# Routed experts on one core: rows are gathered by a sorted list of row numbers, and the first expert's group takes in most of the sorting

## The diff under test

Attention writes each row tile to DRAM as soon as it is there, with the row's token number behind it. Routing builds one-hot matrices of each row's place (its lane and its tile) and multiplies them with the row numbers and the gates, so that both come out in sorted order. The experts' stage then gathers the rows by these numbers straight into their sorted SBUF tiles, where they are multiplied by the sorted gates. The first expert's group begins when three tiles and three weight pieces are ready. Its steps take in three further tiles each until all 24 are done, and two weight pieces each, up to the second expert's last. A wait for all nine pieces at the start of a group becomes one for the first three, with a wait for each further one where it is used. Declarations of tiles and semaphores are cut from the diff.

```diff
+
+            def keep_rows(it):
+                sp.wait_ge(s_o, it.n + 1)
+                sp.dma_start(x_rows[P * it.n:P * it.n + P, :], xrows[:, it.n, :]).then_inc(s_kept, 16)
 
...
             def body(it):
                 keys, nxt, rows_of = it.after(SQUARE + B), it.after(B), it.after(KQ)
+                if it.n == 0:
+                    sp.wait_ge(s_tok, 3)
+                if it.n >= 1:
+                    keep_rows(it.after(-1))
                 if it.n >= 0 and nxt.exists():
...
             each_item(-SQUARE, body)
+            keep_rows(Item(0, NT - 1))
+            sp.wait_ge(s_kept, 16 * NT)
...
+            for f in range(2):
+                nc.gpsimd.iota(tok_id[CH * f:CH * f + CH].rearrange("p c b -> p (c b)"),
+                               pattern=[[P, NCH], [CH, 2], [2 * S, 2]], base=S * f, channel_multiplier=1).then_inc(s_tok, 1)
+                pool.wait_ge(s_tok, f + 1)
+            nc.gpsimd.tensor_copy(xrows[:, :, DM], tok_id[:].rearrange("p c b -> p (c b)")).then_inc(s_tok, 1)
...
-        before = sb("before", [P, P])
+        ones = sb("ones", [P, P], F16)
+        less_all = sb("less_all", [P, P], F16)
+        lane = sb("lane", [P, P])
+        number = sb("number", [P, NT])
+        number_i = sb("number_i", [P, NT], I32)
...
+        onehot = sb("onehot", [P, E_N, NT], F16)
         incl = sb("incl", [P, E_N, NT])
-        excl = sb("excl", [P, E_N, NT])
+        gate_u = sb("gate_u", [P, NT])
+        gate_16 = sb("gate_16", [P, 2, NT], F16)
+        at_lane = sb("at_lane", [P, NT, P], F16)
+        at_tile = sb("at_tile", [P, NT, NT], F16)
+        moved = sb("moved", [P, NT, 3, NT], F16)
+        pos_i = sb("pos_i", [P, 3, NT], I32)
...
+                return of.unsqueeze(2).to_broadcast([P, NT, NT])
+
+            pool.wait_ge(s_at, 1)
+            nc.gpsimd.tensor_tensor(moved[:, :, 0], at_tile[:], onto_tiles(number[:]), ALU.mult).then_inc(s_mn, 1)
+            pool.wait_ge(s_g16, 2)
+            for a in range(2):
+                nc.gpsimd.tensor_tensor(moved[:, :, 1 + a], at_tile[:], onto_tiles(gate_16[:, a]),
+                                        ALU.mult).then_inc(s_mg, 1)
...
-            onehot = work[:, 4].rearrange("p t e -> p (t e)")
-            nc.tensor.matmul(m_bank[0][:, 0:192], before[:], onehot, start=True, stop=True)
-            nc.tensor.matmul(m_bank[1][:, 0:192], ones[:], onehot, start=True, stop=True).then_inc(s_mp, 1)
+            pe.wait_ge(s_pool, 1)
+            counted = onehot[:].rearrange("p e t -> p (e t)")
+            nc.tensor.matmul(m_bank[0][:, 0:192], ones[:], counted, start=True, stop=True)
+            nc.tensor.matmul(m_bank[1][:, 0:192], less_all[:], counted, start=True, stop=True).then_inc(s_mp, 1)
+
+            pe.wait_ge(s_mn, 1)
+            for t in range(NT):
+                pe.wait_ge(s_al, t + 1)
+                last = nc.tensor.matmul(lt_bank[0][:, 0:NT], at_lane[:, t, :], moved[:, t, 0, :],
+                                        start=t == 0, stop=t == NT - 1)
+            last.then_inc(s_np, 1)
+            pe.wait_ge(s_mg, 2)
+            for t in range(NT):
+                last = nc.tensor.matmul(lt_bank[1][:, 0:2 * NT], at_lane[:, t, :],
+                                        moved[:, t, 1:3, :].rearrange("p a t -> p (a t)"), start=t == 0, stop=t == NT - 1)
+            last.then_inc(s_gp, 1)
...
-            nc.vector.tensor_tensor(work[:, 4], work[:, 5], over_e(mx[:, 1]), ALU.is_equal).then_inc(s_oh, 1)
+            nc.vector.tensor_tensor(onehot[:].rearrange("p e t -> p t e"), work[:, 5], over_e(mx[:, 1]),
+                                    ALU.is_equal).then_inc(s_oh, 1)
...
             dve.wait_ge(s_mp, 1)
-            link(nc.vector.tensor_copy(tot_et[:], m_bank[1][:, 0:192].rearrange("p (t e) -> p e t", e=E_N)))
-            link(nc.vector.tensor_tensor_scan(incl[:].rearrange("p e t -> p (e t)"),
-                                              tot_et[:].rearrange("p e t -> p (e t)"), zero192[:], 0.0,
-                                              ALU.add, ALU.add))
-            link(nc.vector.tensor_tensor(excl[:], incl[:], tot_et[:], ALU.subtract))
-            link(nc.vector.tensor_tensor(work[:, 6], m_bank[0][:, 0:192].rearrange("p (t e) -> p t e", e=E_N),
-                                         excl[:].rearrange("p e t -> p t e"), ALU.add))
-            link(nc.vector.tensor_tensor(work[:, 7], work[:, 6], work[:, 4], ALU.mult))
-            link(nc.vector.tensor_reduce(pos_f[:], work[:, 7], axis=AX.X, op=ALU.add))
-            nc.vector.tensor_copy(pos_i[:], pos_f[:])
-
-            link(nc.vector.tensor_tensor(cnt[:], incl[:, :, NT - 1], excl[:, :, 0], ALU.subtract))
+            link(nc.vector.tensor_tensor_scan(incl[:].rearrange("p e t -> p (e t)"), m_bank[0][:, 0:192],
+                                              zero192[:], 0.0, ALU.add, ALU.add))
+            link(nc.vector.tensor_tensor(work[:, 6].rearrange("p t e -> p (t e)"),
+                                         incl[:].rearrange("p e t -> p (e t)"), m_bank[1][:, 0:192], ALU.add))
+            link(nc.vector.tensor_tensor(work[:, 7].rearrange("p t e -> p (t e)"),
+                                         work[:, 6].rearrange("p t e -> p (t e)"),
+                                         onehot[:].rearrange("p e t -> p (e t)"), ALU.mult))
+            link(nc.vector.tensor_reduce(pos_f[:], work[:, 7].rearrange("p t e -> p (t e)")
+                                         .rearrange("p (e t) -> p t e", e=E_N), axis=AX.X, op=ALU.add))
+            link(nc.vector.tensor_copy(pos_i[:, 0], pos_f[:]))
+            nc.vector.tensor_scalar(pos_i[:, 2], pos_i[:, 0], 7, None, ALU.logical_shift_right).then_inc(s_pi, 1)
+            nc.vector.tensor_scalar(pos_i[:, 1], pos_i[:, 0], P - 1, None, ALU.bitwise_and).then_inc(s_pi, 1)
+            dve.wait_ge(s_pi, 2)
+            nc.vector.tensor_tensor(at_tile[:], lane[:, 0:NT].unsqueeze(1).to_broadcast([P, NT, NT]),
+                                    pos_i[:, 2].unsqueeze(2).to_broadcast([P, NT, NT]), ALU.is_equal).then_inc(s_at, 1)
+            link(nc.vector.tensor_copy(pos_f[:], pos_i[:, 1]))
+            for t in range(NT):
+                nc.vector.tensor_scalar(at_lane[:, t, :], lane[:], pos_f[:, t:t + 1], None, ALU.is_equal).then_inc(s_al, 1)
+            dve.wait_ge(s_g16, 1)
+            nc.vector.tensor_tensor(gate_16[:, 1], gate_u[:], gate_16[:, 0], ALU.subtract).then_inc(s_g16, 1)
+
+            link(nc.vector.memset(start[:], 0.0))
+            link(nc.vector.tensor_copy(start[:, 1:E_N], incl[:, 0:E_N - 1, NT - 1]))
+            link(nc.vector.tensor_tensor(cnt[:], incl[:, :, NT - 1], start[:], ALU.subtract))
...
-            link(nc.vector.tensor_copy(tiles[:, :, 2], excl[:, :, 0]))
...
+            link(nc.vector.tensor_copy(tiles[:, :, 2], start[:]))
+            dve.wait_ge(s_np, 1)
+            nc.vector.tensor_scalar(source[:], lt_bank[0][:, 0:NT], float(MID), None, ALU.add)
+            dve.wait_ge(s_gp, 1)
+            link(nc.vector.tensor_copy(gate_u[:], lt_bank[1][:, 0:NT]))
+            nc.vector.tensor_tensor(gate[:], gate_u[:], lt_bank[1][:, NT:2 * NT], ALU.add)
...
+        RING = 8
+        FIRST = 3
+        PER_STEP = 3
...
-        h_bank, y_bank, th_bank, ty_bank, sort_bank = bank[0:2], bank[2:5], bank[5:7], bank[7], bank[1:5]
...
+        def gated_by_scalar(t):
+            return t % 3 == 2
+
+        def sorted_in_step(m):
+            first = FIRST + PER_STEP * m
+            return range(min(first, NT), min(first + PER_STEP, NT))
+
+        def pieces_in_step(m):
+
+            first = 3 + 2 * m
+            return [divmod(k, NPC) for k in range(first, min(first + 2, 2 * NPC))]
...
             for j in range(NPC):
                 stage_piece(0, j, j >= NSLOT)
-            sp.wait_ge(s_sc, 16 * NT)
-            for t in range(0, NT, LOADED):
-                sp.dma_start(xrows[:, t:t + LOADED, :], x_sorted[P * t:P * (t + LOADED), :]
-                             .rearrange("(t p) w -> p t w", p=P)).then_inc(s_row[t // LOADED], 16)
             for e in range(1, E_N):
                 for j in range(NPC):
                     stage_piece(e, j, True)
...
             for t in range(NT):
-                pool.wait_ge(s_gated[t % 2], t // 2 + 1)
+                need(pool, s_row[t % RING], 16 * (t // RING))
                 nc.gpsimd.indirect_dma_start(
-                    out=x_sorted, out_offset=bass.IndirectOffsetOnAxis(ap=place[:, t:t + 1], axis=0),
-                    in_=xrows[:, t, :], in_offset=None).then_inc(s_sc, 16)
+                    out=xrows[:, t, :], out_offset=None,
+                    in_=x_rows, in_offset=bass.IndirectOffsetOnAxis(ap=source[:, t:t + 1], axis=0)).then_inc(s_row[t % RING], 16)
...
         def _(pe):
-            at = shares(pe)
-            for t in range(NT):
-                pe.wait_ge(s_row[t // LOADED], 16)
-                if t >= 4:
-                    pe.wait_ge(s_tl, t - 3)
+            def sort_tile(t):
```

(139 more changed lines are left out.)

21 lines of the change are left out of this document (12 added, 9 removed).

## What the kernel has to compute

```python
for t in range(S):   # attention: B=4, H=8, S=768, D=48; k_n is k divided by its norm
    y[:, :, t] = einsum('bhd,bhde->bhe', q[:, :, t], state)
    v_old = einsum('bhde,bhd->bhe', state, k_n[:, :, t])
    state = state + beta[:, :, t] * einsum('bhd,bhe->bhde', k_n[:, :, t], v[:, :, t] - v_old)
# rows: x of N=3072 rows, D=384 columns (all heads of one position side by side)
expert_idx = argmax(xn @ en.T / tau, axis=1)        # E=8 experts
gate_w = softmax(logits)[row, expert_idx]
for e in range(8):                                   # w1[e]: 384x1024, w2[e]: 1024x384
    mask = expert_idx == e
    out[mask] = gate_w[mask] * (relu(x[mask] @ w1[e]) @ w2[e])
# dense: w_in 384x2048, w_out 2048x384
h = x @ w_in
result = where(h > 0, h, exp(min(h, 0)) - 1) @ w_out
```

## The kernel as it stood

| what | value |
|---|---|
| median of 3 runs | 1015.26 us (1013.93 to 1017.53) |
| the profiled execution | span 1015.2 us |
| TensorE matmul busy | 892.6 us, 88% |
| VectorE busy | 565.0 us, 56% |
| ScalarE busy | 561.2 us, 55% |
| GpSimd busy | 240.1 us, 24% |
| attention's last copy into the rows | at 304.94 us, 0.48 us |
| a load of 192 KB, issue to landing | 2.5 us |
| a scatter, issue to landing | 3.7 us |
| 346 to 382 us | TensorE busy 0, granted clock 0.50, DMA share 0.68 |
| 382 to 402 us | TensorE busy 13.5 us, granted clock 0.73, DMA share 0.88 |
| 402 to 440 us | TensorE busy 36.8 us, granted clock 0.96, DMA share 0.43 |
| VectorE's low part of the hidden values in a step | 524 ns |

### Profiler output for the unedited kernel

One profiled execution on the slowest core, in us unless ns is written; L12 is line 12 of the kernel. 1 busy time (PEld: TensorE's weight loads), 2 busy tenths in 40 slices (PEclk: granted clock), 3 DMA queues, 4 the chain that ended last, 5 costly groups with the idle time before them and its releaser, 6 DMA issues. The chain is left out here.

```text
span 1015.2 us, 27398 instructions
## 1 busy us (share of the span) xinstructions
PE 892.6 (88%) x11523; PEld 606.0 (60%) x11523; DVE 565.0 (56%) x998; ACT 561.2 (55%) x1045; POOL 240.1 (24%) x291
## 2 busy tenths in 40 slices
PE   3798898989979206999999999999999999999995
PEld 3688787878865104666766676555555555555553
DVE  7677777777645625666555632544444444444442
ACT  3677677777736414666666643545454454544542
POOL 5476666656531271000000000001001010000101
PEclk9999999999998657999999999999999999999998
DMA  8144333432000267544544400000000000000000
GB/s 307 47 131 125 116 109 120 118 93 84 29 3 1 94 233 265 157 144 149 157 147 146 135 1 2 1 1 32 1 1 33 1 31 0 8 23 0 32 1 31
DMA packets 38108, 78.80 MB, mean 78 GB/s; under 512 B 3816, under 2 KB 26480, under 8 KB 38000
## 3 DMA queue, kind: packets, MB, share of 16 engines
q1 hardware_dynamic: 34928, 67.77, 21.3%
q0 software_dynamic: 3072, 9.45, 2.5%
HBM read 67.76 MB, written 9.45 MB: 76 GB/s over the span
## 5 line engine op out<-in xcount | busy, mean ns | idle before, releaser
L1411 PE MATMUL bankH<-rows_or_y,wd 128*128 128x512 f16 (+1 forms) x864 | 201.8, 379 | 1.7 <-PEq L1050 1.7
L1423 PE MATMUL bankO<-wd,gd_hi 128*128 128x384 f16 x768 | 187.4, 326 | 0.6
L1411 PEld LDWEIGHTS bankH<-rows_or_y,wd 128*128 128x128 f16 x864 | 84.5, 98 | 93.6 <-issue 1.8
L1423 PE MATMUL bankO<-wd,gd_lo 128*128 128x384 f16 x384 | 125.2, 326 | 0.0
L656 DVE CAST_PREDICATED merge<-pair_mask,bankA 128x512 f16<-128x512 uint16 x120 | 85.2, 710 | 51.6 <-PE bankA L378 51.1
L1423 PEld LDWEIGHTS bankO<-wd,gd_hi 128*128 128x128 f16 x768 | 74.6, 98 | 62.1 <-DVE gd_lo L1485 2.8
L1508 POOL DMA_INDIRECT out<-o_rows,dest x24 | 25.7, 1069 | 346.7 <-ACT o_rows L1462 290.4
L1478 DVE SCALAR_TENSOR_TENSOR gd<-hd_exp,hd 128x512 f32<-128x512 f32 x96 | 66.4, 692 | 66.8 <-ACT hd_exp L1448 66.8
L1485 DVE SCALAR_TENSOR_TENSOR gd_lo<-gd,gd_hi 128x512 f16<-128x512 f32 x96 | 66.4, 692 | 64.5 <-ACT gd_hi L1456 64.5
L1456 ACT ACTIVATE gd_hi<-gd 128x512 f16<-128x512 f32 x96 | 60.5, 630 | 69.0 <-DVE gd L1478 68.9
L1202 PE MATMUL bankM<-xs_t,we 128*128 x576 | 95.7, 316 | 1.6 <-DVE xs_t L1324 1.6
(11 more groups left out here) (199 smaller groups left out, 1634.5 us busy)
## 6 DMA issues: line engine op xcount, KB each, us to landing
kq_t<-in_kq_rows SPq DMA_DIRECT2D x24, 512.0 KB, 4.6
stage<-in_moe_w SPq DMA_DIRECT2D x24, 512.0 KB, 3.6
stage<-in_moe_w SPq DMA_DIRECT2D x32, 384.0 KB, 3.6
k_tok<-in_k_pad SPq DMA_DIRECT2D x24, 384.0 KB, 3.5
rows_or_y<-x_sorted SPq DMA_DIRECT2D x12, 385.0 KB, 6.9
k_norm<-in_k_tok SPq DMA_DIRECT2D x24, 192.0 KB, 2.5
v_in<-in_v_tok SPq DMA_DIRECT2D x24, 192.0 KB, 2.5
stage<-in_moe_w_in SPq DMA_DIRECT2D x8, 384.0 KB, 3.2
```

Of the source, the lines that this page charges most:

```text
L1411: last = nc.tensor.matmul(h_bank[f % 4][:, :], wd1[:, a, c, P * f:P * f + P], y_t[:, b, c, bass.ds(blk * NB, NB)], start=c == a == b == 0, ...
L1423: last = nc.tensor.matmul(o_bank[s][:, 0:DM], (g_lo if a else g_hi)[:, f % 4, P * s:P * s + P], wd2[:, b, f, :], start=f == a == b == 0, s ...
```

## A guess before measuring

No engine was taken as the bound, but a chain of stages: experts' stage near 358 instead of 346, first expert's group ending near 421 instead of 425.7, so 4 to 5 us gained: 1011 us, range 1001 to 1020.

## Measured

Change in run time: +0.91%.

The changed kernel takes 1026.44 us (median of 5 runs, 1022.29 to 1028.32), the kernel before on the same chip 1017.53 us (5 runs, 1013.93 to 1020.83). The ratio is 1.0091, with a 95% interval of 1.0066 to 1.0116: slower, by about 9 us. The profiled execution of the changed kernel is the quickest of its five and has a span of 1020.6 us; the profiled one of before spans 1015.2 us. So the two traces differ by 5.4 us, and some 3.5 us of the difference of the medians are not in them.

A forecast was written before the change was run, and what follows sets the result against it.

The forecast's parts named there:

- the effect of the stores on attention: Attention: the only charge for the stores was the last one's landing, about 2.7 us; no slowing of the loop was listed.
- a landing at the stage's end: End of attention: the stage now ends with a store's landing after its last copy, about 2.7 us by loads of the same size.
- the time from the start of the experts' stage to the first group: Experts' stage: first gather about 3.1 us on GpSimd, some 3.5 to land; three tiles ready near 371, from a start near 358.
- Routing was forecast to grow by 9 to 10 us: Routing: adds lane comparisons, two GpSimd products and two runs of 24 small matmuls, saves about 2 us of counting; net 9 to 10.
- The 24 lane comparisons: Routing: 24 added comparisons on VectorE, about 0.22 us each.
- The group: First expert's group: eight steps and the end come to 50 us, against 23 before, ending near 421.
- The step: First group: 5.2 us of VectorE work per step, about 6.3 us with waits in a loop with ScalarE and TensorE.
- The claim that most of an early start is given back inside the group: First expert: begins 31 us earlier, but its longer group gives most back, leaving 4 to 5 us gained.
- The rival that the prediction named: First group: TensorE stays at clock 0.5, weight pieces land late; 7.8 us steps, group end 433, 1022 us; slower overall had 0.25.

## Looking back

### Why the prediction was wrong

The forecast was 4 to 5 us faster (1011 us); measured was 9 us slower (1026.4 against 1017.5). The main cause of the measured outcome is a cost that was not in the sum: attention writes its rows to DRAM while it runs. With these stores alone added to the old kernel it took 1025.6 us against 1016.4. With the changed kernel's stores moved out of attention into routing, it took 1015.0 us against 1016.4. A second cost of nearly the same size, reads of numbers into registers, stands beside it; without the two the change would have been a gain.

The step that failed first was the effect of the stores on attention. The prediction charged them with a landing at the stage's end, 2.7 us, and put their effect inside attention's loop at nothing, without a reason. The landing was right: 2.4 us in the trace. But the loop's last row copy came 9.5 us later. Putting the stores behind all loads in the queue changed nothing (1027.4 us against 1016.4), and storing four columns in place of 384 brought the loop back (last copy at 305.1 us, as at 304.9). So it is bytes, not order or instructions. They show as TensorE's idle time with no wait behind it: 5.6 us in the old kernel's loop, 12.8 in the changed one's, 11.0 and 11.1 with the stores alone, before or behind the loads, 4.7 with four columns.

The second step that failed was the time from the start of the experts' stage to the first group, put at 13 us. It took 21.4. The term left out was the reads of 24 numbers into registers on each of three engines, which now stand ahead of the first weight piece, the first gating and the first transpose; in the old kernel they stood in a wait that hid them. With the stores in routing, moving most of these reads behind the first tiles let the group begin after 13.8 us and brought the kernel from 0.9979 of the old one's time to 0.9890, or 9 us. With the stores left in attention, the same move brought it to 1015.9 us beside 1015.3 for the old one, 8.5 us less than the changed kernel by the ratios.

With both costs gone the kernel took 1005.5 us against 1017.3. That is 12 us faster, where the forecast was 4 to 5, so the rest of the sum was too high by some microseconds. In that trace the group ended at 415.9 us, not at 421.

Near the truth were these terms. Routing was forecast to grow by 9 to 10 us, and its part from the softmax on grew by 8.7; that the whole stage grew by only 6.7 is probably luck: the granted clock rose sooner behind its first transposes. The 24 lane comparisons were put at 0.22 us each; 5.71 us for 24 is 0.24. The group was forecast at 50 us and lasted 45.6. The step was forecast at 6.3 us, in a loop of three engines, of which VectorE's own work is 5.2. In the trace of the changed kernel the transposes of two steps stand 5.3 to 6.6 us apart, 5.75 in the mean, with 0.5 to 2.8 us of TensorE's time idle in front of them. That this loop, and not landing rows, made most of the idle time is shown by gating one step ahead, with the stores in routing and the reads later: the idle time in front of the transposes fell from 10.5 to 4.6 us, and the kernel from 1005.5 to 1001.5 us.

The claim that most of an early start is given back inside the group also held. With the stores in routing, the group began 26 us earlier than in the old kernel and ended at the same time. With all 24 tiles sorted before the group the kernel took 1.0005 of the old one's time, against 0.9979, a difference that the intervals do not separate; in the traces the group ended 0.9 us later, counted from its stage's start. So what the change gains lies in gathering instead of scattering and reloading, and routing's growth uses it up.

The rival that the prediction named was not what happened. It had TensorE stuck at half its clock and steps of 7.8 us, group end at 433, 1022 us. The group did end near there, at 431.3, but from a late start and with shorter steps than forecast. In the group the granted clock was at the lower of its two levels only up to 389.2 us, from 396.1 to 399.5 and from 413.1 to 416.5 us.

By stage, the forecast had the experts' stage start at 358 and the group at 371 and end at 421 us. The trace had 364.4, 385.8 and 431.3. Of the 10 us between the ends, the late start of the stage is 6.4 (9.5 from attention's loop, less 0.3 at its end and 2.8 in routing), the reads and what goes with them 8.4, and the shorter group gives back 4.4.

How bytes make TensorE stand still is seen in the trace's transfer records. One queue carries only instructions, in packets of 16 KB (86 packets, 1.41 MB in the changed kernel). The stalls of over 0.55 us in attention with no wait behind them went from 4 (4.5 us) to 9 (11.8 us), and each of the 13 ends 2.2 to 2.6 us after the start of such a packet: in the changed kernel, for the longest, packets at 128.3 and 175.9 us, TensorE back at 130.7 and 178.2. Such a packet starts only every 5 us, so 13 of 13 is no chance. Number and length of the packets did not change (50 and 49 in the loop, about 1 us each). The reading is that TensorE ran out of instructions and waited for the next block, and that with the stores' traffic more blocks came late; no run changed the fetches themselves. The Trainium skill, Runtime: NRT & Kernel Launch, section Instruction fetch mechanics, says that instructions come in blocks of 16 KiB over a DMA queue and that crossing a block is mostly hidden. The packet size agrees, and 40 of the 49 packets pass without such a stall beside the stores; the other nine cost 11.8 us. Loads of the same size in place of the stores gave 1021.8 us against 1015.3, with 7.4 us of such idle time against 5.6, so traffic of any kind does part of it.

Why writing costs more stays open, and so do the remaining 2 to 3 us of the loop's 9.5. The clock can be a part of these: it was at its lower level for 10.6 us of the changed kernel's loop, against 4.4 in the old one's. But it was for 9.2 us in the loop of the kernel with its stores in routing too, whose last copy was on time.

### What to carry to other kernels

A transfer that nothing waits for can still slow a stage whose engines are nearly full: look for the idle time with no wait behind it, and put such bytes where the DMA engines and the compute engines are not both needed (here routing, DMA share 0.00 to 0.07 before the move: 1015.0 us against 1016.4, where the changed kernel took 1026.4 against 1017.5). When work is moved forward into a wait, look at what else stood in that wait, since instructions that no view counts as busy, as the register reads here, come out on the path. When a stage is spread into the steps of the next one, sum the in-order work of each engine for a step first, and try starting each step's first link one step ahead.

### What the runs showed of the hardware

- 4.7 MB of stores beside a loop with a DMA share of 0.2 to 0.5 up to 260 us cost 9 us in a program of 1016 us (ratio 1.0085, 1.0063 to 1.0107). The operations kept their durations: of the costliest in the loop, VectorE's merges took 711 ns in the changed kernel and 710 before, ScalarE's two splits 584 and 590 against 583 and 589. Two slices of the loop, the kernel before (first) and the changed one; columns are busy times of PE, PEld, DVE, ACT and POOL, then the granted clock, the DMA share and GB/s:

```profile
...
170.00:180.00 10.00, 8.17 (x212) 7.16 (x209) 7.15 (x14) 6.42 (x13) 6.84 (x10) 1.00 0.23 62
...
```

```profile
...
170.00:180.00 10.00, 7.10 (x172) 6.38 (x173) 5.80 (x10) 5.49 (x11) 3.05 (x5) 0.88 0.45 128
...
```

In the second, TensorE stood still for 2.3 us up to 178.2 us, and the granted clock was at the lower of its two levels, 1.2 GHz, from 177.6 to 181.0 us; in the kernel before it did not fall in the loop until the last item. With the stores alone it fell at the same place, from 178.0 to 181.4 us; but the kernel with its stores in routing shows such a fall too, from 125.3 to 128.7 us.

- A read of one value from SBUF into a register, in a row of 24, takes about 0.54 us on ScalarE, 0.62 on VectorE and 0.65 on TensorE (13.0, 14.8 and 15.5 us for the 24, with the stores in routing). On ScalarE they filled the 13.0 us in which it did nothing else in front of its first weight piece; with one read left there, it took that piece 9.8 us sooner, and 3.3 us of what remained was the wait for the piece to land.
- Operations of VectorE took longer beside two products on GpSimd (2.27 us from 359.4): the comparison of tails 1.42 us, against 0.52 in the kernel before, where GpSimd was idle, and a subtraction of 8 columns 1.00 us against 0.17. The Trainium skill, SBUF — State Buffer, section Who interferes with whom, says that a VectorE instruction with two SBUF inputs contends with a GpSimd instruction that reads SBUF; both of these have two, and the trace agrees. The kernels with the stores in routing show the same two durations.
- Indirect DMAs of 128 rows leave GpSimd at the same pace whether they scatter or gather: about 1.25 us from most to the next in both kernels.
